# Every second later query tile's probabilities turned by the DMA engines, with another cut of the token chunks

## The chip, the cores and the metric

The kernel runs on one core of a Trainium2 chip. The metric is the time of one execution on the device in microseconds (us); lower is better. Within the core five engines run their own instruction streams side by side: TensorE (PE, matrix products), VectorE (DVE), ScalarE (ACT), GpSimd (POOL) and SyncE (SP, which here only issues DMAs). They meet through semaphores. Each stream runs in order: an instruction that waits holds up all that stands behind it on its engine.

## What is computed

Attention with a threshold over 4 x 8 heads of 576 tokens with 64 values each, then a mixture of four dense experts over all 2304 tokens:

```
scores = (q @ k^T) / sqrt(64)                 # per head, 576 x 576
keep scores >= max(row) - tau, the rest is -1e9
attn   = softmax(scores);  x = attn @ v       # x: 2304 tokens x 512 after the heads are put side by side
p      = domain_probs / sum(domain_probs)
out    = sum over e of  p[:, e] * (relu(x @ w1[e]) @ w2[e])     # w1: 512 x 1024, w2: 1024 x 512, four experts
```

All in 32-bit floats. The kernel keeps that accuracy by splitting each operand into a high part in a rounded format (`fp32r`) and the low remainder, so that each product of the experts takes three matmuls: high by high, high by low, low by high.

## The kernel before

**Units.** The work of attention comes in 144 query tiles of 128 rows, called units `u`. A pair of heads shares its tiles (`Pair`). For one unit PE writes the scores (`s`, lines 782 and 783) into a slot of PSUM, DVE takes the row maximum (`max`, 991) and threshold (`thr`, 995), ACT takes the exponential into the SBUF tile `p` (`exp`, 904), DVE masks and sums (`mask`, 1002) and takes the reciprocal (`rec`, 1007, 1009), and POOL scales (`norm`, 746 and 748). The product with v needs the tile turned, keys on the partitions: PE does five transposes of 128x128 into the PSUM tile `t_ps` (`tr`, line 794), ACT copies them out as the high part `pt_hi` (`phi`, 915), and DVE takes the low part (`plo`, 1014 and 1019). `pv` (821, 823) then multiplies a part of up to 448 columns, some units at once, with v, and ACT, DVE and POOL turn the result into `x_hi` and `x_lo` (`xo`, `xs`, `x_hi`, `x_lo`). The first 24 units (`SOLID`) go another way (`pv32`, 806), with three `p` tiles, and stay as they are. From unit 24 on there are two `p` tiles, taken in turn, and one score slot.

**Chunks.** The 2304 tokens go through the experts in five chunks of 384, 512, 384, 512 and 512. For each chunk and each expert PE does `up` (848 to 850: weights stationary, the chunk's tokens move, as many columns as the chunk has tokens) and `down` (863 to 865: 512 columns for each 128 tokens). Both alternate between two PSUM banks: a group may start when the group two before has been read by ACT and DVE (`hhi` 940 and `hlo` 1042, or `acc` 1055 and 1059). While the experts of chunk c run, the units of chunk c+1 are done in between (`VISITS` lists which tokens of which batch belong to which chunk). The first 24 units have nothing beside them; the last chunk has no units beside it.

**Weights.** Each chunk reads all 64 pieces of weights, 256 KB each (`w_load`, 709), into one of `STAGES` = 4 staging tiles; ACT makes the high part (`whi`, 950), POOL or now and then DVE the low part (`wlo` 760, `wlo_dve` 1036), in a ring of `RING` = 14 pieces that PE frees again.

**Order.** What stands where in each stream is set when the kernel is built: `timeline` gives each step a due time from tables (`ALONE`, `AMONG`, `PLAN`), and `settle` plays the steps through with assumed durations (`TAKES`, `LANDS` for a DMA's landing, `SLACK`), each engine taking the step that is due first of those that can go. That order is then fixed in the streams. All loads and stores stand in one stream, that of SP.

## Time and profile before

| | us |
|---|---|
| median of three runs | 1090.0 (1089.19 to 1090.68) |
| the profiled execution, device time | 1088.7 |
| its span in the profile | 1086.7 |

| engine | busy us | share of the span |
|---|---|---|
| PE | 1061.0 | 98% |
| PEld (weight loads of PE, which overlap it) | 931.5 | 86% |
| DVE | 674.6 | 62% |
| POOL | 629.0 | 58% |
| ACT | 562.2 | 52% |

The device time of the profiled execution is 2.0 us longer than its span, and 1.3 us shorter than the median. Times in rows of the trace count from the span's start. Matmuls overlap in the pipeline, so that the duration written beside one is not what it costs: what one costs is the distance from its start to the next one's. The granted clock is the full one in every stretch.

### The profile page before, as it was taken

The page shows a single profiled execution, that of the slowest core. Times are in us where ns is not written, and L with a number is a line of the kernel's source. Part 1 is how long each engine was busy: PE and PEld are TensorE (multiplying, and loading weights), DVE is VectorE, ACT ScalarE, POOL GpSimd, SP SyncE. Part 2 cuts the span into 40 slices and gives each one's busy share as a digit, 9 for nine tenths or more (in the row PEclk, how much of TensorE's full clock was granted, in tenths as well). Part 3 has the DMA queues.
Part 4 walks back from the last instruction along what each step waited for, and adds up shares of the span by engine and source line. Part 5 has one row for each costly group of instructions (what it writes and reads, how often), then busy time and mean ns, then how long its engine had stood idle before and what let it go on. Part 6 is the DMA issues. An engine that isn't in the chain of part 4 may idle for free.

```text
span 1086.7 us, 17018 instructions
## 1 busy us (share of the span) xinstructions
PE 1061.0 (98%) x5752; PEld 931.5 (86%) x5752; DVE 674.6 (62%) x1505; ACT 562.2 (52%) x990; POOL 629.0 (58%) x659
## 2 busy tenths in 40 slices
PE   5899999999999999999999999999999999999998
PEld 5789899899888888888899999988888888888887
DVE  6988788787887788777777878752122133343331
ACT  6776566666766647566475656644233232242330
POOL 6756576767886748667486867656444342232220
PEclk9999999999999999999999999999999999999999
DMA  6534344445544424223333433333333244233311
GB/s 163 155 111 123 87 123 133 131 128 156 148 148 120 137 57 121 92 85 115 103 124 111 127 115 116 90 100 123 94 110 88 72 123 136 87 107 97 107 58 39
DMA packets 96788, 121.08 MB, mean 111 GB/s; under 512 B 41152, under 2 KB 45248, under 8 KB 96704
## 3 DMA queue, kind: packets, MB, share of 16 engines
q1 hardware_dynamic: 96400, 119.68, 37.0%
q8 instruction: 47, 0.77, 0.3%
q10 hardware_dynamic: 304, 0.33, 0.1%
q14 instruction: 37, 0.30, 0.1%
HBM read 115.25 MB, written 4.72 MB: 110 GB/s over the span
## 4 chain that ended last, share of the span: by engine, by line
PE 92%; DVE 4%; issue 1%; ACT 1%; POOL 1%; DMA 1%; SPq 0%; ACTq 0%; DVEq 0%
PE e_ps L863 12%; PE e_ps L865 12%; PE e_ps L864 12%; PE e_ps L848 12%; PE e_ps L850 12%; PE e_ps L849 12%; PE t_ps L794 6%; PE s_ps L782 3%; PE x_ps L821 3%; PE s_ps L783 3%; PE x_ps L823 3%; PE x_ps L806 1%; DVE p L1002 1%; DVE small L991 1%; DVE q_hl L972 0%
## 5 line engine op out<-in xcount | busy, mean ns | idle before, releaser
L760 POOL TENSOR_TENSOR w_lo<-stage,w_hi 128x512 fp32r<-128x512 f32 x272 | 355.8, 1319 | 275.6 <-ACT w_hi L950 275.3
L950 ACT ACTIVATE w_hi<-stage 128x512 fp32r<-128x512 f32 x320 | 194.1, 625 | 177.3 <-PE e_ps L865 120.6
L848 PE MATMUL e_ps<-x_hi,w_hi 128*128 128x512 f32 (+1 forms) x640 | 241.3, 377 | 0.2 <-DVE h_lo L1042 0.2
L850 PE MATMUL e_ps<-x_hi,w_lo 128*128 128x512 f32 (+1 forms) x640 | 236.2, 369 | 0.0
L849 PE MATMUL e_ps<-x_lo,w_hi 128*128 128x512 f32 (+1 forms) x640 | 235.8, 368 | 0.0
L863 PE MATMUL e_ps<-w_hi,h_hi 128*128 128x512 f32 x576 | 229.8, 399 | 0.0
L865 PE MATMUL e_ps<-w_hi,h_lo 128*128 128x512 f32 x576 | 225.2, 391 | 0.0
L864 PE MATMUL e_ps<-w_lo,h_hi 128*128 128x512 f32 x576 | 224.8, 390 | 0.0
L1042 DVE SCALAR_TENSOR_TENSOR h_lo<-e_ps,h_hi 128x512 fp32r<-128x512 f32 (+1 forms) x160 | 101.8, 636 | 127.1 <-ACT h_hi L940 125.1
L940 ACT ACTIVATE h_hi<-e_ps 128x512 fp32r<-128x512 f32 (+1 forms) x160 | 88.6, 554 | 118.0 <-PE e_ps L850 117.2
L904 ACT ACTIVATE p<-s_ps,small 128x576 f32<-128x576 f32 x132 | 97.4, 738 | 73.2 <-DVE small L991 72.7
L850 PEld LDWEIGHTS e_ps<-x_hi,w_lo 128*128 128x128 f32 x640 | 120.1, 188 | 15.6
L848 PEld LDWEIGHTS e_ps<-x_hi,w_hi 128*128 128x128 f32 x640 | 120.3, 188 | 13.7 <-DVE h_lo L1042 0.4
L849 PEld LDWEIGHTS e_ps<-x_lo,w_hi 128*128 128x128 f32 x640 | 120.4, 188 | 13.3
L865 PEld LDWEIGHTS e_ps<-w_hi,h_lo 128*128 128x128 f32 x576 | 108.1, 188 | 23.8
L864 PEld LDWEIGHTS e_ps<-w_lo,h_hi 128*128 128x128 f32 x576 | 108.4, 188 | 18.6
L1002 DVE SCALAR_TENSOR_TENSOR p<-s_ps,small,p 128x576 f32<-128x576 f32 x132 | 107.7, 816 | 26.4 <-ACT p L904 22.9
L863 PEld LDWEIGHTS e_ps<-w_hi,h_hi 128*128 128x128 f32 x576 | 108.3, 188 | 18.5
L748 POOL TENSOR_SCALAR p<-p,small 128x576 f32<-128x576 f32 x144 | 110.6, 769 | 22.9 <-DVE small L1009 11.5
L991 DVE TENSOR_REDUCE small<-s_ps 128x1 f32<-128x576 f32 x132 | 99.7, 756 | 34.2 <-PE s_ps L783 32.6
L915 ACT ACTIVATE pt_hi<-t_ps 128x640 fp32r<-128x640 f32 x120 | 84.4, 703 | 53.5 <-PE t_ps L794 52.2
L1059 DVE SCALAR_TENSOR_TENSOR acc<-e_ps,prob,acc 128x512 f32<-128x512 f32 x54 | 40.5, 750 | 111.2 <-PE e_ps L865 110.8
(64 smaller groups left out, 1465.0 us busy)
## 6 DMA issues: line engine op xcount, KB each, us to landing
stage<-w SPq DMA_DIRECT2D x320, 256.0 KB, 2.9
k_raw<-kT SPq DMA_DIRECT2D x94, 144.0 KB, 2.8
v_raw<-v SPq DMA_DIRECT2D x40, 128.0 KB, 2.2
out<-acc SPq DMA_DIRECT2D x18, 256.0 KB, 2.0
q_raw<-qT SPq DMA_DIRECT2D x32, 144.0 KB, 2.9
q_raw<-qT SPq DMA_DIRECT2D x16, 96.0 KB, 2.6
v_raw<-v SPq DMA_DIRECT2D x80, 16.0 KB, 2.1
q_raw<-qT SPq DMA_DIRECT2D x16, 80.0 KB, 2.4
```

Source lines behind the costliest of these rows:

```text
L748: gp.tensor_scalar(tile, tile, col(total, u), 1.0, ALU.mult, ALU.mult).then_inc(s_norm, 1)
L760: gp.tensor_tensor(w_lo[:, m % RING, :], stage[:, m % STAGES, :], w_hi[:, m % RING, :], ALU.subtract).then_inc(s_wl, 1)
L848: mm(ps[:, 0:n], w_hi[:, piece, tile], x_hi[:, k, cols], start=k == 0, stop=False)
L849: mm(ps[:, 0:n], w_hi[:, piece, tile], x_lo[:, k, cols], start=False, stop=False)
L850: op = mm(ps[:, 0:n], w_lo[:, piece, tile], x_hi[:, k, cols], start=False, stop=k == KT - 1)
L863: mm(ps, h_hi[:, f, tile], w_hi[:, piece, :], start=f == 0, stop=False)
L864: mm(ps, h_hi[:, f, tile], w_lo[:, piece, :], start=False, stop=False)
L865: op = mm(ps, h_lo[:, f, tile], w_hi[:, piece, :], start=False, stop=f == FT - 1)
L950: run(w_hi[:, m % RING, :], stage[:, m % STAGES, :], copy).then_inc(s_wh, 1)
L991: ve.tensor_reduce(col(neg_m, u), s_slot(u), AX.XY, ALU.max, negate=True).then_inc(s_max, 1)
L1002: ve.scalar_tensor_tensor(out=tile, in0=s_slot(u), scalar=col(thr, u), in1=tile, op0=ALU.is_ge, op1=ALU.mult, accum_out=col(total, u)).the ...
L1042: ve.scalar_tensor_tensor(out=h_lo[:, g.j, c0:c0 + n], in0=e_ps[:, g.bank, 0:n], scalar=0.0, in1=h_hi[:, g.j, c0:c0 + n], op0=ALU.max, op1 ...
```

## The change

Three things change together. Their tables of due times are new as a whole (`ALONE`, `AMONG`, `PLAN`, `SLACK`), so that the streams are ordered anew everywhere.

**Turning by DMA.** From unit 24 on, units with an odd number (`by_dma`; 60 of 120) aren't transposed by PE. ACT copies the upper 16 bits of each value of `p` into one half of the tile `planes` (`p_up`), POOL the lower 16 bits into the other (`p_down`). SP writes both to DRAM (`p_out`, 320 KB, into one of two buffers `rows16`) and reads them back with a transposing DMA of 16-bit elements (`p_in`), which leaves the 32-bit values, turned, in the SBUF tile `turned`. ACT and DVE then make the high and the low part from there (`phi_sent`, `plo_sent`), in place of from `t_ps`. There is one `planes` and one `turned`: `p_up` and `p_down` wait for the `p_out` before, `p_out` for the `p_in` two before, `p_in` for its own `p_out` and the `plo_sent` before.

**Chunks.** 384, 384, 384, 512 and 640 tokens. With 640 tokens each `up` group is cut in two of 320 columns, and the fifth tile of sums lies in `x_sum`. The cut of the units into pairs follows (`VISITS`).

**Room.** To make place for the new tiles `RING` is 13 and `STAGES` 3.

```diff
-RING = 14
-STAGES = 4
+RING = 13
+STAGES = 3
...
-               for n, first in ((384, 0), (512, 384), (384, 896), (512, 1280), (512, 1792)))
-WIDEST = 512
+               for n, first in ((384, 0), (384, 384), (384, 768), (512, 1152), (640, 1664)))
+WIDEST = 640
...
+def by_dma(u):
+
+    return u >= SOLID and u % 2 == 1
...
-LANDS = 2.4
+LANDS = dict(p_out=5.0, p_in=6.0)
...
+        planes = sb("planes", [P, 2, PAD], U16)
+        rows16 = [nc.dram_tensor(f"rows16_{i}", [2 * P, PAD], U16, kind="Internal").ap() for i in range(2)]
+        turned = sb("turned", [P, PAD])
...
+                elif name == "p_out":
+                    u, = x
+                    sp.wait_ge(s_p_up, sent(u))
+                    sp.wait_ge(s_p_down, sent(u))
+                    if sent(u) > 2:
+                        sp.wait_ge(s_p_in, (sent(u) - 2) * 16)
+                    sp.dma_start(rows16[sent(u) % 2].rearrange("(p h) n -> p h n", h=2), planes[:]).then_inc(s_p_out, 16)
+                elif name == "p_in":
+                    u, = x
+                    sp.wait_ge(s_p_out, sent(u) * 16)
+                    if sent(u) > 1:
+                        sp.wait_ge(s_plo_sent, sent(u) - 1)
+                    sp.dma_start_transpose(turned[:].bitcast(U16).rearrange("p (k n) -> p k n", n=2 * P),
+                                           rows16[sent(u) % 2]).then_inc(s_p_in, 16)
...
+                elif name == "p_down":
+                    u, = x
+                    pool.wait_ge(s_norm, u + 1)
+                    if sent(u) > 1:
+                        pool.wait_ge(s_p_out, (sent(u) - 1) * 16)
+                    gp.tensor_copy(planes[:, 0, :], sixteen(u)[:, 0, :]).then_inc(s_p_down, 1)
...
+                    if kept(part.unit) > SOLID:
+                        pe.wait_ge(s_plo, kept(part.unit) - SOLID)
+                    if sent(part.unit):
+                        pe.wait_ge(s_plo_sent, sent(part.unit))
...
+                elif name == "p_up":
+                    u, = x
+                    act.wait_ge(s_norm, u + 1)
+                    if sent(u) > 1:
+                        act.wait_ge(s_p_out, (sent(u) - 1) * 16)
+                    run(planes[:, 1, :], sixteen(u)[:, 1, :], copy).then_inc(s_p_up, 1)
...
+                elif name == "phi_sent":
+                    u, = x
+                    act.wait_ge(s_p_in, sent(u) * 16)
+                    if parts_before(u):
+                        act.wait_ge(s_pv, parts_before(u))
+                    run(pt_hi[:, :, pt_cols(u)], sent_tile, copy).then_inc(s_phi_sent, 1)
...
+                elif name == "plo_sent":
+                    u, = x
+                    dve.wait_ge(s_phi_sent, sent(u))
+                    ve.tensor_tensor(pt_lo[:, :, pt_cols(u)], sent_tile[:, 0:QT - 1, :], pt_hi[:, 0:QT - 1, pt_cols(u)],
+                                     ALU.subtract)
```

SP's stream where it loads the second chunk's weights, before. `q_raw`, `k_raw` and `v_raw` are loads for a head, `stage` a piece of weights:

```order
L679 DMA k_raw<-kT 64x576 x2
L671 DMA q_raw<-qT 64x576 x2
L709 DMA stage<-w 128x512
L695 DMA v_raw<-v 128x4x64
L698 DMA v_raw<-v 64x64 x2
L709 DMA stage<-w 128x512 x4
```

The same stream where it loads the second chunk's weights, now. `rows` is the DRAM buffer `rows16`:

```order
L757 DMA rows_1<-planes 128x1280
L750 DMA stage<-w 128x512
L720 DMA k_raw<-kT 64x576 x2
L712 DMA q_raw<-qT 64x384 x2
L750 DMA stage<-w 128x512
L763 DMA_TRANSPOSE turned<-rows_0 128x5x256
L750 DMA stage<-w 128x512 x2
L757 DMA rows_0<-planes 128x1280
```

Between two pieces of weights there now stands a write to DRAM or a transposing read, about one of each for every four pieces.

ACT's stream in the stage of the third chunk's experts, before. `w_hi` is a piece of weights, `h_hi` the read-out of an `up` group, `pt_hi` the high part of a turned tile:

```order
L950 ACTIVATE w_hi<-stage 128x512
L940 ACTIVATE h_hi<-e_ps 128x384
L904 ACTIVATE p<-s_ps,small 128x576
L915 ACTIVATE pt_hi<-t_ps 128x5x128
L950 ACTIVATE w_hi<-stage 128x512
L940 ACTIVATE h_hi<-e_ps 128x384
```

The same stream and stage now:

```order
L1031 ACTIVATE w_hi<-stage 128x512
L996 ACTIVATE pt_hi<-turned 128x5x128
L1021 ACTIVATE h_hi<-e_ps 128x384
L1031 ACTIVATE w_hi<-stage 128x512
L1002 ACTIVATE x_sum<-x_ps 64x192
L963 ACTIVATE v_hl<-v_raw 128x5x64
L990 ACTIVATE pt_hi<-t_ps 128x5x128
L1021 ACTIVATE h_hi<-e_ps 128x384
L1031 ACTIVATE w_hi<-stage 128x512
L979 ACTIVATE planes<-p 128x640
```

Behind the read of `turned` (L996), which waits for the transposing DMA, and behind the copy into `planes` (L979), which waits for the write to DRAM before, the read-outs of the `up` groups now stand.

## Rows read from the trace of the kernel before

**Rows 1.** The page: TensorE's busy time, and in 40 slices (tenths)
```profile
PE 1061.0 (98%) x5752; PEld 931.5 (86%) x5752; DVE 674.6 (62%) x1505; ACT 562.2 (52%) x990; POOL 629.0 (58%) x659
PE   5899999999999999999999999999999999999998
```
**Rows 2.** Windows, one per chunk: stretch, its us, busy of each engine, clock, DMA share
```profile
83.06:278.37 195.31, 193.77 (x1152) 178.68 (x1151) 156.47 (x359) 124.21 (x230) 136.95 (x152) 1.00 0.44 128
278.37:541.57 263.20, 261.52 (x1448) 225.94 (x1447) 208.34 (x488) 159.33 (x277) 180.49 (x207) 1.00 0.37 111
541.57:735.11 193.54, 193.31 (x1147) 179.34 (x1145) 143.15 (x346) 116.25 (x204) 139.79 (x150) 1.00 0.36 112
735.11:909.19 174.08, 174.08 (x770) 144.14 (x768) 36.71 (x51) 54.53 (x96) 77.78 (x61) 1.00 0.35 103
909.19:1086.00 176.81, 174.24 (x769) 143.96 (x767) 60.80 (x78) 50.53 (x90) 40.26 (x29) 1.00 0.29 88
```
**Rows 3.** Waits of TensorE, 83.06 to 735.11 us: total, times, longest
```profile
PE s_ps L782 <- DVE p L1002: 1.7, 2, 1.5
```
**Rows 4.** The chain that ended last, 541 to 580 us: start, us, what
```profile
541.27 0.55 PE t_ps L794 x5
...
562.24 0.55 PE t_ps L794 x5
```
**Rows 5.** Timeline of TensorE: start and duration in us; first and last of runs
```profile
600.17 0.33 PE L849 MATMUL e_ps<-x_lo,w_hi 128*128 128x384 f32 x1
...
602.10 0.29 PE L782 MATMUL s_ps<-k_hh,q_hl 128*128 128x288 f32 x1
```
**Rows 6.** The same view, a part of `pv` with 320 columns and what follows
```profile
169.27 0.31 PE L821 MATMUL x_ps<-pt_hi,v_hl 128*128 128x320 f32 x1
...
170.60 0.39 PE L863 MATMUL e_ps<-w_hi,h_hi 128*128 128x512 f32 x1
```
**Rows 7.** The same, with 192 columns
```profile
668.07 0.25 PE L821 MATMUL x_ps<-pt_hi,v_hl 128*128 128x192 f32 x1
...
669.05 0.42 PE L863 MATMUL e_ps<-w_hi,h_hi 128*128 128x512 f32 x1
```
**Rows 8.** The same, with 256 columns
```profile
663.04 0.28 PE L821 MATMUL x_ps<-pt_hi,v_hl 128*128 128x256 f32 x1
...
663.99 0.28 PE L821 MATMUL x_ps<-pt_hi,v_hl 128*128 128x256 f32 x1
```
**Rows 9.** Groups by line, POOL, third chunk (541.57 to 735.11): count, busy, mean ns, idle
```profile
L760 POOL TENSOR_TENSOR w_lo<-stage,w_hi 128x512 fp32r<-128x512 f32 x64 | 82.4, 1297 | 21.1 <-ACT w_hi L950 21.0
L748 POOL TENSOR_SCALAR p<-p,small 128x576 f32<-128x576 f32 x35 | 26.3, 752 | 3.3
L746 POOL TENSOR_SCALAR p<-p,small 128x64 f32<-128x64 f32 x35 | 13.0, 371 | 18.7 <-DVE small L1009 18.6
```
**Rows 10.** The same view and stretch, ACT
```profile
L950 ACT ACTIVATE w_hi<-stage 128x512 fp32r<-128x512 f32 x64 | 39.3, 625 | 4.7 <-DMA stage<-w 3.2 <-PE e_ps L865 1.3
L915 ACT ACTIVATE pt_hi<-t_ps 128x640 fp32r<-128x640 f32 x36 | 25.3, 703 | 15.5 <-PE t_ps L794 15.1
L940 ACT ACTIVATE h_hi<-e_ps 128x384 fp32r<-128x384 f32 x32 | 15.6, 489 | 14.1 <-PE e_ps L850 14.1
```
**Rows 11.** The same view and stretch, DVE
```profile
L1014 DVE TENSOR_TENSOR pt_lo<-t_ps,pt_hi 128x512 fp32r<-128x512 f32 x36 | 24.8, 689 | 12.2 <-ACT pt_hi L915 11.8
L1019 DVE TENSOR_TENSOR pt_hi<-t_ps,pt_hi 64x128 fp32r<-64x128 f32 x36 | 10.6, 295 | 0.5
```
**Rows 12.** The page: a DMA queue (packets, MB, share), issues with us to landing
```profile
q1 hardware_dynamic: 96400, 119.68, 37.0%
stage<-w SPq DMA_DIRECT2D x320, 256.0 KB, 2.9
v_raw<-v SPq DMA_DIRECT2D x40, 128.0 KB, 2.2
```
**Rows 13.** Line 709, the loads of weights: time from issue to landing
```profile
DMA to landing us min/median/max: 2.3/2.9/5.5
```

More of the change, by code:

```diff
@@ L99 @@
 TURNS = 2 * len(PAIRS)
-LONE = sum(pair.units for pair in PAIRS if pair.c == 0) + EARLY
 SOLID_PAIRS = sum(pair.solid for pair in PAIRS)
-SOLID = sum(pair.units for pair in PAIRS if pair.solid)
+SOLID = LONE = sum(pair.units for pair in PAIRS if pair.solid)
 PAIRS_TO = [sum(pair.c <= c for pair in PAIRS) for c in range(len(CHUNKS))]
@@ L125, in p_before, with sent, kept, sent_before @@
     return max((i for i in range(u) if p_slot(i) == p_slot(u)), default=None)
+def by_dma(u):
+    return u >= SOLID and u % 2 == 1
+SENT_STEPS = ("p_up", "p_down", "p_out", "p_in", "phi_sent", "plo_sent")
+def sent(u):
+    return sum(by_dma(i) for i in range(u + 1))
+def kept(u):
+    return u + 1 - sent(u)
+def sent_before(u):
+    return max(i for i in range(u) if by_dma(i))
+def kept_before(u):
+    return max((i for i in range(u) if not by_dma(i)), default=None)
 def operands(u):
@@ L275, in timeline @@
         unit(PLAN["first"] + PLAN["period"] * u, u, ALONE)
-    t = PLAN["first"] + PLAN["period"] * (LONE - EARLY) + PLAN["experts"]
+    t = PLAN["first"] + PLAN["period"] * LONE + PLAN["experts"]
     add(PLAN["prob"], "prob", 0)
@@ L360, in takes, with follows @@
     return TAKES[name]
-def follows(name, x, half=2):
-    def whole(kind, u):
-        return (kind, u, halves_of(u)[-1])
+def follows(name, x, part=0):
     if name == "prob":
@@ L392, in follows @@
     if name == "exp":
-        return [("max", x)] + ([whole("tr", p_before(x))] if p_before(x) is not None else [])
+        return [("max", x)] + p_free(x)
     if name == "mask":
@@ L408, in follows @@
     if name == "pv":
-        return [whole("plo", x.unit), ("v_lo", x.turn),
+        return [("plo_sent" if by_dma(u) else "plo", u) for u in (x.unit - 1, x.unit) if u >= SOLID] + [("v_lo", x.turn),
                 ("xs", PARTS[x.index - 2]) if x.index >= 2 else x_low(PAIRS[SOLID_PAIRS - 2 + x.index])]
@@ L444, in follows, with p_free @@
     return [("acc", x)]
+def p_free(u):
+    before = p_before(u)
+    if before is None:
+        return []
+    return [("p_up", before), ("p_down", before)] if by_dma(before) else [("tr", before)]
 def k_low(turn):
@@ L495, in release @@
             awaits[s] -= 1
-            if awaits[s] == 0 and step[1:] != ("slack",) and ENGINE[s[0]] == "PE" and ENGINE[step[0]] != "PE":
+            slack = SLACK.get(s[0])
+            if awaits[s] == 0 and step[1:] != ("slack",) and slack and ENGINE[step[0]] != ENGINE[s[0]]:
                 awaits[s] = 1
                 then[s, "slack"] = [s]
-                landing.append((now + SLACK, len(order), (s, "slack")))
+                landing.append((now + slack, len(order), (s, "slack")))
             elif awaits[s] == 0:
@@ L514, in settle @@
                 order.append((name, step[1:]))
-                landing.append((free[engine] + (LANDS if engine == "SP" else PASSES), len(order), step))
+                landing.append((free[engine] + (LANDS.get(name, 2.4) if engine == "SP" else PASSES), len(order), step))
         now = min([landed[0] for landed in landing] + [t for t in free.values() if t > now])
@@ L785, in _ @@
                 elif name == "tr":
-                    u, half = x
+                    u, = x
                     pe.wait_ge(s_norm, u + 1)
-                    if 0 < u <= SOLID:
-                        pe.wait_ge(s_phi, turned(u - 1))
-                    elif u:
-                        pe.wait_ge(s_plo, low_turned(u - 1, half))
-                    for k in range(QT)[TURNED[half]]:
+                    before = kept_before(u)
+                    if before is not None and before < SOLID:
+                        pe.wait_ge(s_phi, kept(before))
+                    elif before is not None:
+                        pe.wait_ge(s_plo, kept(before) - SOLID)
+                    for k in range(QT):
                         tile = slice(k * P, (k + 1) * P)
@@ L1054, in _ @@
                             dve.wait_ge(s_out, CHUNKS[g.c][2] // P * 16)
-                        ve.tensor_scalar(acc[:, g.j, :], e_ps[:, g.bank, :], weight, None, ALU.mult
+                        ve.tensor_scalar(acc_tile(g.j), e_ps[:, g.bank, :], weight, None, ALU.mult
                                          ).then_inc(s_acc, 1)
```

130 lines of the change are left out of this document (71 added, 59 removed), and 7 rows, old and new, of the table VISITS.

## The prediction

> **What bounds the kernel now.** I read the page first: TensorE is busy 98% of the span, and in 38 of 40 slices 90% or more [rows 1]. Next the windows by chunk, because a mean over the span may hide a stage with another limit: in all four chunks that follow the first 83 us PE is busy for all but 2 us of each [rows 2]. Then PE's waits over 83.06 to 735.11 us, the stretch in which attention runs beside the experts: the longest entry is 1.7 us in total [rows 3]. So what counts is the sum of what PE's instructions cost, as long as nobody makes PE wait. DVE reaches 208 of 263 us and POOL 180 of 263 in the fullest chunk [rows 2]: they have room, but not without end.
>
> **Part 1, what PE no longer does.** 60 units lose their five transposes. In the chain of work that ended last five of them take 0.55 us [rows 4], and the chain has them as PE work with nothing beside them. 60 x 0.55 = -33.0 us.
>
> **Part 2, the other cut of chunks, on PE.** `down` keeps its 1728 matmuls of 512 columns. `up` had 768 matmuls of 384 columns and 1152 of 512; now it has 768 of 320, 1152 of 384 and 384 of 512. Prices are distances between starts: 384 columns 1.93 us over 11 matmuls = 0.175 [rows 5]; 320 columns 1.33 / 9 = 0.148 [rows 6]; 512 columns 174.08 us for the fourth chunk's 768 = 0.227 [rows 2]. Before: 134.4 + 261.5 = 395.9. After: 113.7 + 201.6 + 87.2 = 402.5. That is +6.6 us, the price of 384 more matmuls for the same columns. `pv` swaps 72 matmuls of 320 and 72 of 256 columns for 72 of 384 and 72 of 192: 192 columns 0.98 / 9 = 0.109 [rows 7], 256 columns 0.95 / 8 = 0.119 [rows 8]; 72 x (0.175 + 0.109 - 0.148 - 0.119) = +1.2 us. The scores keep their 640 matmuls. PE's sum: -33.0 + 6.6 + 1.2 = **-25.2 us**.
>
> **Part 3, the turning path, off PE as long as it keeps pace.** Each sent unit costs ACT one more copy of 640 columns (nearest row 0.703 us [rows 10]), POOL one copy (nearest row the scaling of 576 columns, 0.752; at worst like the 512-column subtraction, 1.297 [rows 9]) and SP two issues. None of it is on PE. But there is one `turned` tile, so the sent units go through a loop: the transposing read lands after a time L, `phi_sent` 0.70 [rows 10], `plo_sent` 0.69 + 0.30 [rows 11], then the next read may be issued. That is L + 1.7, and I add 2.0 for four hand-overs and for what stands ahead in the in-order streams of ACT, DVE and SP (an estimate: about one instruction of 0.5 to 0.7 us on each). The loop needs L + 3.7 us.
>
> How long may it take? Chunks one to four took 652.05 us up to 735.11 plus 174.08 [rows 2]. A chunk of 384 costs PE 384 x 0.175 + 288 x 0.227 = 132.6 us for its experts, one of 512 174.1. So attention took 652.05 - 2 x 132.6 - 174.1 = 212.8 us; now it takes 212.8 - 33.0 + 1.2 = 181. The four chunks that carry attention now are 3 x 132.6 + 174.1 + 181 = 753 us of PE work, less some 10 ahead of the first transposing read and 40 behind the last `pv` (174 matmuls stand between it and the fifth chunk). 703 / 60 = **11.7 us of PE work for each sent unit**. The loop keeps pace while L is under 11.7 - 3.7 = 8.0 us.
>
> L is in no row. It moves 320 KB. Low end: a load of 128 KB lands in 2.2 us and one of 256 KB in 2.9 [rows 12]; on that line 320 KB take 3.3. High end: the queue's 96400 packets took 37.0% of 16 engines' span [rows 12], so 0.37 x 16 x 1086.7 / 96400 = 67 ns each; cut at 128 elements of 16 bits, 320 KB are 1280 packets, 80 per engine, 5.3 us, and with 1.5 us for the start of a transfer (the same line at no bytes) 6.8. I take 5.5: the load in 256-byte packets (`v_raw`) shows that small packets alone don't slow a transfer to a multiple, yet this one writes in turned order and queues behind weights, which land as late as 5.5 us themselves [rows 13]. The loop then takes 9.2 of 11.7 us, and what is late next is nothing on PE.
>
> The transfers in the rows are all plain, and none shows what turning costs. The Trainium skill, in "VectorE: DVE Perf Modes", The three transpose paths, gives 1309 ns for one 128x128 block of 16 bits by DMA; ten such blocks in a row would be 13.1 us, an estimate from that figure. "Advanced Engine Details and Errata", X-Bar Transpose, of the same skill says the opposite, that transposing transfers are as fast as others, which would be near my low end.
>
> **Part 4, what queues behind the new waits.** `phi_sent` waits on ACT with `hhi` and `whi` behind it, and PE has two banks for `up`: a late turn reaches PE within two groups, some 4 us, and not only at `pv`. The same holds for `p_up`, which waits for the write before it. This is why I don't cost it at nothing: +2 us for single late turns (between 0 and 10). On SP the transposing read waits for `plo_sent` with weights behind it; the ring of 13 pieces covers that with 13 x 2.8 us of PE work, since (132.6 + 49) / 64 = 2.8 us pass per piece. With three staging tiles a piece may take 3 x 2.8 = 8.5 us from issue to its low part; it needs 2.9 + 0.63 + 1.30 = 4.8 and the issue [rows 9, 10, 12]. The first 83 us have the same units and one piece of weights less, in a new order: 0 +- 2.
>
> **Sum.** -25.2 + 2 = -23 us. The profiled execution's 1088.7 becomes 1065.5, and the median, 1.3 above it, 1090.0 - 23 = **1067 us**.
>
> **Rivals.** *A, the loop is the bound.* If L is above 8.0, each further us costs 60 us: PE does its 11.7 us and waits for the rest. From L = 8.4 the gain is gone; L = 9 gives 1127, L = 10 gives 1187. For it: no row shows a turning transfer, it queues in one ring with four pieces of weights per turn, and `turned` is single. Against it: the plain transfers leave it more than a factor of two. By the 13.1 us of the Trainium skill (same page and section) it would be 5.1 x 60 = 306 us on top, 1373. This is the case on the other side; 0.23.
>
> *B, POOL becomes the bound.* In the third chunk POOL was busy 139.8 of 193.5 us: 82.4 for 64 low parts, 39.3 for 35 scalings, 18.1 for the rest [rows 2, 9]. In the new second chunk, with 182 us of PE work, it has 82.4 + 36 + some 26 (more loads fall there) + 16 copies of 0.75 to 1.3 = 156 to 165 us, 86 to 91%, and part of its idle time are waits on DVE that it can't fill [rows 9]. If it falls behind by 5 to 10 us in each of the second and third chunk, 1077 to 1087, and at the far end no gain at all; 0.15.
>
> *C, the transfer doesn't do what it says,* for instance goes element by element: 163840 pieces would make L hundreds of us and the whole a multiple; 0.02.
>
> **How the numbers follow.** Forecast, PE bound with small losses, 1058 to 1078: 0.60. B: 0.15, of which 0.05 falls within 0.2% of 1090.0 (what a measurement of this kernel can tell from no change) and 0.10 is faster. A: 0.23, nearly all slower, 0.05 of it below 1115. C: 0.02. So faster 0.70, same 0.05, slower 0.25. The range reaches down to 1058, where the losses are nothing and the first stage gains, and up into A until two in ten are left: 1115.
>
> **What would show it.** Right: 420 transposes in the profile, PE at 98%, landing of the transposing read (issue to landing, in the page's DMA part) under 8 us, `phi_sent`'s wait for it in ACT's list short, five chunks of about 180, 180, 180, 208 and 224 us. Wrong by A: ACT's longest wait is for the DMA into `turned`, PE's waits for `h_lo` and `pt_lo` grow, evenly over the four chunks and not in the last. Wrong by B: POOL above 95% in the second and third chunk, ACT and SP waiting for it. The number with most weight is L; after it the 2.0 us of hand-overs.

## The result, and the profile after

The changed kernel takes **1140.8 us** (median of 4 runs, 1138.8 to 1142.2) beside 1090.3 us for the kernel before on the same chip: a ratio of 1.045, 95% interval 1.0434 to 1.0466. That is slower by 50 us, where 1067 us were forecast. Its profiled execution has a span of 1137.1 us.

The page of the kernel after, against [rows 1]: TensorE's busy time, its 40 slices, and the engines on the chain that ended last.
```profile
PE 1059.6 (93%) x5836; PEld 940.1 (83%) x5836; DVE 718.2 (63%) x1537; ACT 601.3 (53%) x1078; POOL 686.9 (60%) x715
...
PE   5989989899989989898989889999999999999998
...
PE 74%; DVE 9%; issue 5%; POOL 4%; ACT 3%; DMA 2%; SPq 1%; ACTq 0%; DVEq 0%; POOLq 0%
```
A slice is 28.4 us. Of the eleven slices that read 8, nine lie between 142 and 682 us, inside the first three chunks. The windows by chunk, against [rows 2] (stretch, its us, then PE, PEld, DVE, ACT and POOL busy, clock, DMA share, GB/s):
```profile
83.81:287.24 203.43, 188.54 (x1072) 168.20 (x1071) 163.44 (x357) 134.25 (x251) 157.63 (x172) 0.99 0.68 179
287.24:493.20 205.96, 187.07 (x999) 167.15 (x998) 152.40 (x324) 124.75 (x220) 158.44 (x167) 0.98 0.62 168
493.20:700.13 206.93, 187.00 (x1029) 165.89 (x1028) 146.21 (x318) 121.93 (x216) 152.68 (x161) 0.99 0.59 162
700.13:911.88 211.75, 209.75 (x1020) 175.31 (x1019) 121.45 (x242) 103.60 (x179) 125.64 (x127) 1.00 0.48 134
911.88:1137.10 225.22, 221.95 (x1249) 202.54 (x1247) 71.21 (x114) 59.81 (x123) 40.63 (x30) 1.00 0.24 73
```
I summed each chunk's matmuls at the prices of [rows 2 and 5 to 8]. The first three chunks took 22.9, 29.1 and 28.8 us more than that sum, the fourth 4.7, the last 2.6 (its last chunk took the kernel before 2.7 more); in the first three chunks of the kernel before the same figure was 3.8, 4.6 and 1.8. So the matmuls cost what was forecast, and 81 us of stalls and of stretches at a lower clock (told at the end) stand between them. The loss is spread over the three chunks in which the work of attention is densest.

Who is waited for, from 83 to 735 us, against [rows 3] (total us, times, longest):
```profile
PE s_ps L843 <- DVE p L1083: 19.9, 16, 3.5
PE x_ps L886 <- issue: 18.2, 25, 2.9
PE t_ps L856 <- DVE pt_hi L1098: 7.9, 6, 3.2
PE e_ps L913 <- DVE h_lo L1128: 3.2, 6, 1.0
```
The largest entry of before was 1.7 us. The scores wait for the masking on VectorE (`p`, L1083) that frees the one score buffer. Where the second row says "issue", the view names no releaser, but the times do: all 25 of these waits of `pv` end 0.10 us after the end of a `plo_sent` (L1106). So PE waits for that subtraction directly, 18.2 us in all. The longest of them, with the POOL instruction beside it (DVE, POOL, PE):
```profile
628.39 1.39 DVE L1106 TENSOR_TENSOR pt_hi<-turned,pt_hi 64x128 fp32r<-64x128 f32 x1
```
```profile
627.84 1.79 POOL L788 TENSOR_TENSOR k_ll<-k_raw,k_hh 128x576 fp32r<-128x576 f32 x1 [0.34 <-ACT k_hh L957]
```
```profile
629.88 0.39 PE L886 MATMUL x_ps<-pt_hi,v_hl 128*128 128x320 f32 x1 [2.90 <-issue]
```
The subtraction takes 1.39 us, and ends 0.15 us behind the POOL instruction.

The turning itself was quick. The line of the transposing read:
```profile
L763 SPq DMA_TRANSPOSE turned<-rows x60: 1253/1338/2309, 92.0 to 857.8; - x60
...
DMA to landing us min/median/max: 3.4/3.8/6.0
```
It lands 3.8 us after its issue (the planes' write after 3.3), and the issue holds SyncE for 1.34 us.

**The longest stall, read in full.** Four engines of the kernel after, around 470 us (start, us, engine, line); first DVE, then POOL, ACT and PE:
```profile
468.99 0.76 DVE L1072 TENSOR_REDUCE small<-s_ps 128x1 f32<-128x576 f32 x1 [0.51 <-PE s_ps L844]
469.78 0.21 DVE L1076 TENSOR_SCALAR small<-small 128x1 f32<-128x1 f32 x1
469.91 1.72 DVE L1102 TENSOR_TENSOR pt_lo<-turned,pt_hi 128x512 fp32r<-128x512 f32 x1
471.65 1.25 DVE L1106 TENSOR_TENSOR pt_hi<-turned,pt_hi 64x128 fp32r<-64x128 f32 x1
472.94 0.82 DVE L1083 SCALAR_TENSOR_TENSOR p<-s_ps,small,p 128x576 f32<-128x576 f32 x1
```
```profile
469.81 2.94 POOL L821 TENSOR_TENSOR w_lo<-stage,w_hi 128x512 fp32r<-128x512 f32 x2
```
```profile
469.78 0.74 ACT L973 ACTIVATE p<-s_ps,small 128x576 f32<-128x576 f32 x1 [0.53 <-DVE small L1072]
```
```profile
473.82 0.61 PE L843 MATMUL s_ps<-k_hh,q_hl 128*128 128x288 f32 x1 [3.48 <-DVE p L1083]
```
The exponential is done at 470.5, and masking could follow. But the two subtractions of `plo_sent` stand ahead of it on DVE, and take 1.72 and 1.25 us where [rows 11] have 0.69 and 0.30. POOL runs two subtractions of weights meanwhile, and the two DVE subtractions end at 471.63 and 472.90, the POOL pair at 472.75. The next unit's scores need the buffer, so PE stands 3.5 us. Not all of this is the subtractions' doing: had the masking begun at 470.5, the scores could have followed at about 471.4 (an estimate from these rows), and PE would still have stood 1.1 us. In `e1` below, which replaces the subtractions, the same wait is 1.2 us.

It is also not typical of the scores. The other three waits of over 2 us before scores are 2.4, 2.7 and 2.5 us (at 168.3, 222.7 and 319.9 us), none has a `plo_sent` between the two units' scores, and `e1` has them at the same three places with 2.8, 2.7 and 2.5 us. There PE's list holds the scores of two units so close together that PE sits out maximum, exponential and masking of the first; `e2`, whose order is another, has no wait at any of these places and no wait for masking above 1.4 us.

The three kinds of subtraction on DVE in the kernel after (min/median/max ns, first and last start), the first two with both operands in SBUF, the third with one in PSUM:
```profile
L1102 DVE TENSOR_TENSOR pt_lo<-turned,pt_hi x60: 671/797/1807, 103.0 to 869.1; 128x512 fp32r<-128x512 f32 x60
```
```profile
L1106 DVE TENSOR_TENSOR pt_hi<-turned,pt_hi x60: 289/709/1429, 104.1 to 869.9; 64x128 fp32r<-64x128 f32 x60
```
```profile
L1094 DVE TENSOR_TENSOR pt_lo<-t_ps,pt_hi x60: 672/692/694, 83.1 to 839.6; 128x512 fp32r<-128x512 f32 x60
```
With PSUM the spread is 22 ns, though 52 of the 60 began beside a running POOL instruction; with two SBUF operands it is 1.1 us. Sorted by whether a POOL instruction was running at their start, 17 of L1102 took 0.68 us on average and 43 took 1.13; of L1106, 20 took 0.29 and 40 took 1.00. This was already to be seen in the kernel before, on a line that I didn't ask for:
```profile
L1036 DVE TENSOR_TENSOR w_lo<-stage,w_hi x48: 672/693/1871, 17.7 to 1054.8; 128x512 fp32r<-128x512 f32 x48
```
The Trainium skill states the rule: by "SBUF — State Buffer", SBUF: two separate sides, a VectorE instruction with two SBUF inputs and a GpSimd instruction that reads SBUF shut each other out for a whole instruction. The traces agree on VectorE's side, by the numbers above. It speaks against this change, and the prediction did not weigh it.

### The profile page after: what moved, and what is told of

Its sections match the earlier page's. It is cut to its first block, busy times and chain, and to the rows that moved or that the text cites. A ratio compares the mean times of both kernels' runs of the same rounds, so it can differ in the third digit from the quotient of the medians.

```text
span 1137.1 us, 17716 instructions
## 1 busy us (share of the span) xinstructions
PE 1059.6 (93%) x5836; PEld 940.1 (83%) x5836; DVE 718.2 (63%) x1537; ACT 601.3 (53%) x1078; POOL 686.9 (60%) x715
## 3 DMA queue, kind: packets, MB, share of 16 engines
q1 hardware_dynamic: 183760, 159.01, 51.1%
## 4 chain that ended last, share of the span: by engine, by line
PE 74%; DVE 9%; issue 5%; POOL 4%; ACT 3%; DMA 2%; SPq 1%; ACTq 0%; DVEq 0%; POOLq 0%
PE e_ps L928 10%; PE e_ps L930 10%; PE e_ps L929 10%; PE e_ps L913 9%; PE e_ps L915 9%; PE e_ps L914 9%; PE t_ps L856 3%; PE s_ps L843 3%; PE x_ps L886 3%; PE s_ps L844 3%; DVE p L1083 2%; PE x_ps L888 2%; POOL w_lo L821 2%; PE x_ps L868 2%; DVE small L1072 2%
## 5 line engine op out<-in xcount | busy, mean ns | idle before, releaser
L913 PE MATMUL e_ps<-x_hi,w_hi 128*128 128x384 f32 (+2 forms) x768 | 261.8, 341 | 3.2 <-DVE h_lo L1128 3.2
L915 PE MATMUL e_ps<-x_hi,w_lo 128*128 128x384 f32 (+2 forms) x768 | 258.3, 336 | 0.0
L914 PE MATMUL e_ps<-x_lo,w_hi 128*128 128x384 f32 (+2 forms) x768 | 257.8, 336 | 0.0
L928 PE MATMUL e_ps<-w_hi,h_hi 128*128 128x512 f32 x576 | 230.4, 400 | 1.9 <-issue 1.8
L930 PE MATMUL e_ps<-w_hi,h_lo 128*128 128x512 f32 x576 | 226.8, 394 | 0.0
L1128 DVE SCALAR_TENSOR_TENSOR h_lo<-e_ps,h_hi 128x384 fp32r<-128x384 f32 (+2 forms) x192 | 106.7, 556 | 98.6 <-ACT h_hi L1021 96.7
L1021 ACT ACTIVATE h_hi<-e_ps 128x384 fp32r<-128x384 f32 (+2 forms) x192 | 93.9, 489 | 118.9 <-PE e_ps L915 117.9
L913 PEld LDWEIGHTS e_ps<-x_hi,w_hi 128*128 128x128 f32 x768 | 144.3, 188 | 10.1 <-DVE h_lo L1128 5.6
L915 PEld LDWEIGHTS e_ps<-x_hi,w_lo 128*128 128x128 f32 x768 | 144.1, 188 | 5.3
L914 PEld LDWEIGHTS e_ps<-x_lo,w_hi 128*128 128x128 f32 x768 | 144.4, 188 | 4.5
L1083 DVE SCALAR_TENSOR_TENSOR p<-s_ps,small,p 128x576 f32<-128x576 f32 x132 | 107.8, 817 | 45.2 <-ACT p L973 41.8
L930 PEld LDWEIGHTS e_ps<-w_hi,h_lo 128*128 128x128 f32 x576 | 109.3, 190 | 23.9
L928 PEld LDWEIGHTS e_ps<-w_hi,h_hi 128*128 128x128 f32 x576 | 109.5, 190 | 23.0 <-issue 4.2
L843 PE MATMUL s_ps<-k_hh,q_hl 128*128 128x288 f32 x296 | 87.8, 313 | 29.6 <-DVE p L1083 21.5
L886 PE MATMUL x_ps<-pt_hi,v_hl 128*128 128x192 f32 (+3 forms) x280 | 79.1, 307 | 19.4 <-issue 19.0
```

Of the source, the lines that this page charges most:

```text
L843: mm(ps[:, c, :], tile, k_hh[turn % 2][:, cols], start=(turn, c0) == uses[0], stop=False)
L886: op = mm(x_ps[:, bank, 0:part.n], tile, pt_hi[:, k, cols], start=k == 0, stop=k == QT - 1)
L913: mm(ps[:, 0:n], w_hi[:, piece, tile], x_hi[:, k, cols], start=k == 0, stop=False)
L914: mm(ps[:, 0:n], w_hi[:, piece, tile], x_lo[:, k, cols], start=False, stop=False)
L915: op = mm(ps[:, 0:n], w_lo[:, piece, tile], x_hi[:, k, cols], start=False, stop=k == KT - 1)
L928: mm(ps, h_hi[:, f, tile], w_hi[:, piece, :], start=f == 0, stop=False)
```

## The experiments

Times are medians of 4 runs (6 for `e5`), ratios against the kernel before on the same chip (1090.6 to 1092.9 us). "Turning" is what the DMA way costs over the same kernel with all units turned by TensorE; by PE's sum it should be -33 us. Where turning is switched off the planner also orders the streams anew, from the same tables. `e1`, `e7`, `e8`, `e9`, `e12`, `e13`, `e17` and `e19` leave out a part of the computation.

**Without turning, and room.** `e2` lets TensorE turn all units (`by_dma` returns `False`) and keeps everything else of the change.

> All units are transposed by TensorE again; chunks of 384, 384, 384, 512, 640, ring of 13, 3 staging tiles and the new tables stay. TensorE's sum against the kernel before: +6.6 for up and +1.2 for pv. If the turning path alone makes the loss: 1096 to 1101. Room theory: the first three chunks stay 25 us each above their matmul sum, 1120 to 1170.

Measured 1113.9 us, 1.0212 [1.0196, 1.0227]. So of the 50 us, 23 come with the rest of the change, and turning costs +26.9 where -33 were due: **60 us are given back**.

```
 e5 (on the kernel before)      e6 (on e2)
-RING = 14                     -STAGES = 3
-STAGES = 4                    +STAGES = 4   (planes and turned left out)
+RING = 13
+STAGES = 3
```


> The kernel before with the ring of 13 pieces and 3 staging tiles of the changed one, nothing else. The second experiment (turning undone, the rest kept) took 1113.9 us, where TensorE's sum gives 1098. Room theory: the smaller room is that difference, so here 1100 to 1110. Table theory (chunks and tables that fit no kernel without turning): within 3 us of 1090.

> The second experiment (all units transposed by TensorE, the new chunks) with 4 staging tiles again, ring still 13. Room theory, the staging tiles: 1098 to 1104. Table theory: stays at 1110 to 1118.

`e5` took 1096.5 us, 1.0054 [1.0035, 1.0073]; `e6` took 1104.6, 1.0126 [1.0113, 1.014]. The smaller room costs 5 to 6 us in the kernel before, and the fourth staging tile alone 9.3 us in the new one (`e2` - `e6`).

**The wait at SBUF.** `e1` replaces the two subtractions of `plo_sent` by one instruction with one SBUF input:
```
-ve.tensor_tensor(pt_lo[...], sent_tile[:, 0:QT - 1, :], pt_hi[...], ALU.subtract)
-ve.tensor_tensor(lo, sent_tile[TAIL:P, QT - 1, :], lo, ALU.subtract).then_inc(s_plo_sent, 1)
+ve.tensor_reduce(spare[:], turned[:], AX.X, ALU.max).then_inc(s_plo_sent, 1)
```


> The low part of the 60 sent units is left out: in place of the two VectorE subtractions with both operands in SBUF (0.98 + 0.79 us in the second chunk's profile, 0.69 + 0.29 us where GpSimd is idle) one reduction of 640 columns from SBUF with one input, about 0.8 us, in the same place of the same order; the low parts there are zero. One memset of some 3 us is added at the start. Port theory (a VectorE instruction with two SBUF operands waits out the GpSimd instruction that runs, and the order was planned with 0.9 us for it): about 0.95 us less per sent unit on VectorE, which waits pass on to TensorE; the time falls by 35 to 60 us, to 1080 to 1105. Order theory (the landing planned at 7.5 us and real at 3.8, all streams fixed to that): falls by less than 10. Room theory (3 staging tiles, 13 pieces, three chunks of 384 columns starve the weights): no change.

Measured 1107.0 us, 1.0161 [1.0144, 1.0178]: 34 us of the 60. That is the largest single effect, and still leaves turning at -7 instead of -33. The reduction takes 0.81 us on average; the two subtractions took 1.77, of which 0.97 is work (0.68 and 0.29 with POOL idle) and 0.8 waiting. So a sixth of what `e1` saves on DVE is not the wait. PE's waits in this run, 83 to 735 us, against the rows of the kernel after:
```profile
PE s_ps L845 <- DVE p L1087: 15.4, 12, 2.8
PE t_ps L858 <- DVE pt_hi L1102: 7.9, 7, 2.9
PE x_ps L888 <- issue: 4.5, 5, 1.6
```
So what goes is above all `pv`'s wait, 18.2 to 4.5 us; the scores' wait falls by 4.5 us only (2.3 us of it in the longest stall), the transposes' not at all.

**Traffic, transfers, copies.** `e7` moves one block of five in both transfers; `e8` copies 128 of 640 columns; `e17` issues no transfer at all.

> The changed kernel with both transfers of each sent unit cut to one of five blocks (64 KB in place of 320), in the same places with the same waits; four fifths of the sent units' turned values are zero, so that part of the computation is left out. All copies and subtractions keep their full size. After the GpSimd port (34 us, first experiment) some 26 us of loss are unexplained. DMA theory (the queue is fuller, weights and heads land later, the transposing issue of 1.3 us holds up SyncE): 1115 to 1128. Otherwise, if only the engines' copies and waits count: 1133 to 1142.

> The changed kernel with the copies into planes cut to 128 of 640 columns on ScalarE and GpSimd (about 0.2 to 0.3 us in place of 0.73 and 0.72); the planes keep zeros elsewhere, so that part of the sent units' values is left out. Transfers and subtractions keep their full size. Theory of the copies (60 x 0.5 us less on two in-order engines, and fewer GpSimd instructions for VectorE to wait out): 1115 to 1130. DMA theory: 1135 to 1141.

> The changed kernel without its 120 transfers: SyncE issues neither the writing of the planes nor the transposing read, and waits for nothing in their place; ScalarE's phi_sent waits for the two plane copies and reads a tile of zeros, so the probabilities of the sent units are left out. Copies, splits, room, chunks, planned order and POOL's load stay. In the trace of the changed kernel SyncE stood 60 us of the stretches with sent units at the issue of the transposing read, waiting for the subtraction before, with the weight loads behind it in its order. Theory of the SyncE queue: what the turning gives back comes largely from there: 1085 to 1112 us. Theory of POOL's load and the port wait alone (they stay): 1128 to 1138 us, little less than with the small transfers (1138.7).

`e7` 1138.8 us, 1.044 [1.0424, 1.0456]; `e8` 1134.6, 1.0387 [1.0361, 1.0413]; `e17` 1138.0, 1.0431 [1.0411, 1.0451]. With the 120 transfers gone the DMA share of q1 falls from 51.1% to 36.4%, and the time by 3 us. **Neither traffic, nor the landing, nor SyncE's queue is the cause.** The copies are worth 6 us.

**How many units.** `e4` sends every fourth unit (`u % 4 == 1`), half as many.

> Only every fourth unit goes the DMA way, 30 in place of 60; all else as in the changed kernel. If each sent unit costs the same (1141 - 1098 + 33 = 76 us over 60 = 1.27 us, less 0.55 of transposes): 1098 + 30 x 0.72 = 1120. If it is a matter of rate (a cycle of 13 us that is too long for 11.7 us of TensorE work), there are now over 20 us for each cycle, the waits go and 1075 to 1090 is left (1098 - 16.5 and small losses).

Measured 1121.5 us, 1.0273 [1.0246, 1.0299]. That is +7.6 over `e2`, where 30 x 0.55 = -16.5 were due: 0.80 us given back for each of 30 units, against 1.0 for each of 60. With twice the time for each turn a loop that is too slow would cost nothing. So it is no limit on the rate; each sent unit has its price.

**The planned order.** `e3` gives the planner the durations that the trace showed; `e9` does it with the edit of `e1`.
```
-p_out=0.6, p_in=1.5, plo_sent=0.9;  LANDS = dict(p_out=5.0, p_in=6.0)
+p_out=0.4, p_in=1.4, plo_sent=1.8;  LANDS = dict(p_out=3.0, p_in=2.5)      (e9: plo_sent=0.8)
```


> The changed kernel with only the planner's durations set to what its profile shows: the transposing read issues in 1.4 and lands 2.5 us later, the write 0.4 and 3.0, the low part of a sent unit takes 1.8 in place of 0.9. The streams are ordered anew, no instruction is added. Order theory: the cycle of a sent unit gets shorter than TensorE's 11.7 us, 1065 to 1105. Port theory: the wait on GpSimd stays (1.77 us), but is planned for; 1100 to 1135. Room theory: within 10 us of 1141.

> The first experiment (low part of sent units left out, one reduction with a single SBUF input in its place, 1107.0 us) with the durations of the third (transposing read 1.4 + 2.5 us, write 0.4 + 3.0) and 0.8 us for the reduction in the planner. If port and order are two separate causes: 34 and 16 us less than 1140.8, 1086 to 1096. If the new order only made room for the wait on the port: 1103 to 1110.

`e3` 1124.9 us, 1.0323 [1.03, 1.0347]; `e9` 1103.8, 1.0121 [1.0105, 1.0138]. The new order wins 16 us with the wait at SBUF and 3 without it. So the order and the wait are not two prices: an order planned for a 0.9 us step stalls when it takes 1.8, and one planned for 1.8 stalls less. Taken in the new order, the wait is worth 21 us (`e3` to `e9`), not 34.

**A better way through.** `e10` splits into two halves of 16 bits ahead of the turning, so the transposing reads land straight in the operand tiles, `phi_sent` and `plo_sent` go away, and the room is that of before; `e11` is the same with TensorE turning. In short, not word for word:
```
-U16 planes, turned, phi_sent, plo_sent;  RING = 13, STAGES = 3
+p_up:   planes[:, 1, 0:SEQ] = bf16(p)              (ACT)
+p_down: planes[:, 0] = p - planes[:, 1]            (POOL)
+p_in:   two transposing reads into pt_hi and pt_lo;  RING = 14, STAGES = 4
```


> A version that goes round the port: high and low part of a sent unit are made before it is turned, as two 16-bit floating-point numbers (ScalarE rounds 576 columns, GpSimd subtracts 512 + 64 columns from SBUF), and two transposing reads write straight into the tiles that pv reads. No ScalarE copy and no VectorE subtraction follows. pt_hi, pt_lo and v_hl are 16-bit for all units, which leaves room for the ring of 14 and 4 staging tiles. The planner has the measured landing times. TensorE's sum is that of the changed kernel, 25 us under the kernel before. If port, order and room were the causes: 1070 to 1090, better than before. If what counts is the latency of the chain through the p tiles or GpSimd's load (some 0.9 us more for each sent unit): 1095 to 1125.

> The control of the run beside it: the same 16-bit tiles, ring 14, 4 staging tiles, new chunks and tables, but TensorE transposes all units. TensorE's sum is 7.8 us over the kernel before. Experiment 6 (ring 13) took 1104.6: here 1098 to 1106. The difference to the run beside it is what the DMA way is worth once nothing follows the turn: -25 if it costs TensorE nothing, and a loss if the chain or GpSimd holds.

`e10` 1128.7 us, 1.0347 [1.0331, 1.0363]; `e11` 1098.2, 1.0059 [1.0042, 1.0075]. `e11` is 7.2 us over the kernel before. That PE's sum for the other cut of chunks is +7.8 makes this look like a confirmation, but it is in part luck: with the 16-bit operands the matmuls of `pv` start 0.083 us apart for 192 columns and 0.163 for 384 (0.111 and 0.174 in the kernel before), some 9 us less in all, an estimate, and PE waits more. Turning costs +30.5 here too, without a two-input subtraction of sent units on DVE. The wait at SBUF was therefore not the whole story. Here POOL has a longer step for each sent unit, and PE's waits show it:
```profile
PE s_ps L847 <- DVE p L1080: 16.0, 15, 2.9
PE e_ps L931 <- issue: 15.6, 13, 3.4
```
All 13 waits of the second row (`down`, 84 to 690 us) end 0.10 us after POOL's low part of a weight piece. In the kernel after the same row has 2 waits and 1.8 us.

**POOL's load.** `e12` and its control `e13` subtract 128 of the 512 columns of the weights' low parts on POOL.
```
-gp.tensor_tensor(w_lo[:, m % RING, :], stage[:, m % STAGES, :], w_hi[:, m % RING, :], ALU.subtract)
+gp.tensor_tensor(w_lo[:, m % RING, 0:P], stage[:, m % STAGES, 0:P], w_hi[:, m % RING, 0:P], ALU.subtract)
```


> The changed kernel with POOL's subtraction of the weights' low parts (w_lo, 1.3 us each) done on 128 of its 512 columns; the other columns of those low parts are zero, so this part of the computation is left out. Everything else, order, copies and transfers, stays. Theory that POOL's load is the root (it was busy in 83 to 90% of each of the three stretches in which units are sent, serves its list in order, and a VectorE subtraction that reads two SBUF tiles takes 1053 ns beside a running POOL instruction rather than 686): POOL loses some 0.9 us of work per piece, the weights' low parts and its copies come on time and the long subtractions become rare; the time falls to 1070 to 1095 us. Theory that the length of the turning cycle itself (issue, landing, two hand-overs, some 13 us per sent unit) is the root, whoever is busy: the cycle barely shortens and the time stays above 1120 us.

> The control of the run before: the same quarter of the weights' low parts, with all probabilities turned by TensorE (chunks, room and tables of the changed kernel). The kernel without turning took 1113.9 us, of which 6 to 9 us came with the smaller room for weights, which a lighter POOL should win back at most: 1100 to 1108 us. What turning by DMA is worth when POOL is light is this run's time less the one before's: +20 to +30 us for the POOL theory, below 0 for the cycle theory.

> The changed kernel with two causes lightened at once: POOL's low parts of the weights on 128 of 512 columns (alone 1109.1 us, 32 less than the changed kernel) and the subtractions of plo_sent, which read two SBUF tiles, replaced by one reduction of the landed tile (alone 1107.0 us, 34 less). Left out: three quarters of the weights' low parts, and the low parts of the sent units' probabilities. If the two are separate prices, they add up: 1072 to 1082 us, and nothing of the 60 us is left over. If they are one (the port wait costs only beside a busy POOL, and a busy POOL only through the port wait): 1100 to 1109 us, and the rest is the transfers and the in-order queues around them.

`e12` 1109.1 us, 1.0163 [1.0148, 1.0178]; `e13` 1110.9, 1.0188 [1.0171, 1.0205]; `e19` (`e12` with the edit of `e1`) 1099.3, 1.0082 [1.0061, 1.0102]. A light POOL is worth 32 us to the changed kernel and 3 to its control. `e12` is between its two expectations, and turning is down to -2. DVE's subtractions in `e12`, from 287 to 493 us (count, busy, mean ns, idle before):
```profile
L1103 DVE TENSOR_TENSOR pt_lo<-turned,pt_hi 128x512 fp32r<-128x512 f32 x17 | 12.8, 755 | 1.4 <-ACT pt_hi L997 1.3
...
L1107 DVE TENSOR_TENSOR pt_hi<-turned,pt_hi 64x128 fp32r<-64x128 f32 x17 | 6.7, 394 | 0.2
```
In the kernel after the means of these two were 981 and 788 ns in that stretch: short POOL instructions shorten the wait. The two causes do not add up: 34 alone, 32 alone, 41.5 together. They are mostly one cause. Left in `e19` is turning at -11.6, some 21 us short of -33. PE's waits there, 84 to 690 us:
```profile
PE s_ps L846 <- DVE p L1088: 15.3, 13, 2.7
PE t_ps L859 <- DVE pt_hi L1103: 7.3, 6, 2.8
```
They are waits of the kernel after (the three of over 2 us before scores have 2.4, 2.7 and 2.5 us here too), at the same places of the program, though DVE now has no subtraction of sent units: scores or transposes that PE's list holds too close behind the scores before them.

**POOL's load in two complete kernels, and the order again.** `e14`, on `e10`, gives every fourth piece's low part to DVE in the first four chunks (`m % 4 == 2`), so far only in the first. `e15` cuts `e10`'s chunks into 384, 640, 640, 640: four passes over the weights, 256 pieces rather than 320. `e20` is `e10` with other tables of due times, and no instruction changed. It has no control of its own with the new tables.
```
-AMONG = dict(load=-10.97, q_hi=-0.1, ... max=1.39, thr=4.48, exp=8.33, mask=10.9, ... pv=15.29, ...
+AMONG = dict(load=-6.15, q_hi=17.51, ... max=-13.51, thr=-106.28, exp=18.39, mask=33.53, ... pv=34.85, ...
```


> The version with 16-bit halves split ahead of the turning (1128.7 us), in which every fourth piece's low parts are subtracted by VectorE in all chunks (so far in none of the first half of each pass outside the last chunks), POOL so has a quarter fewer of its 1.3 us subtractions; complete computation. POOL theory: part of the 30 us over its control is won, 1105 to 1122 us, although VectorE's own subtraction can still wait out a POOL instruction. If POOL's load is not the cause, 1127 to 1135 us, VectorE being later for the probabilities.

> The version with 16-bit halves split ahead of the turning, with chunks of 384, 640, 640 and 640 tokens: four passes over the weights rather than five, so 256 pieces are fetched and split rather than 320, and each piece has more TensorE work (about 13 us of matrix time more in all than the chunks of the kernel before, by the prices of the widths 192 to 512); complete computation. POOL theory: with a fifth fewer pieces POOL's share falls where units are sent, and most of the 33 us of turning that TensorE no longer does is kept: 1071 to 1090 us, perhaps below the kernel before. Cycle theory: the cost of the sent units stays near 60 us: 1115 to 1135 us.

> The version with 16-bit halves split ahead of the turning (1128.7 us; its control with all units turned by TensorE 1098.2), same instructions, with another planned order: the tables of due times (AMONG, PLAN and the entry pv of SLACK) replaced by ones found by trying several thousand on the planner itself, whose own end comes out 2% earlier; complete computation. Theory that the planned order is what keeps the 30 us (in the version before its stalls came once per head, 1.3 to 3.6 us each, at score matmuls placed too soon behind the ones before): a good part goes, 1100 to 1115 us. Theory that the load of POOL (83% busy) and the softmax chain through one score buffer set it under any order: 1122 to 1135 us.

`e14` 1143.6 us, 1.0487 [1.0451, 1.0522]; `e15` 1112.0, 1.0191 [1.0169, 1.0214]; `e20` 1108.9, 1.0159 [1.013, 1.0189]. Less work for POOL at DVE's cost makes it 15 us slower, outside both expectations; fewer pieces win 17, much less than a load theory wants, and outside both expectations; **another order wins 20**. POOL's busy time from 84 to 680 us, first `e10`, then `e20` (busy PE, PEld, DVE, ACT, POOL, clock, DMA share, GB/s):
```profile
84.00:680.00 596.00, 553.32 (x3114) 480.71 (x3113) 409.93 (x969) 360.80 (x650) 494.76 (x570) 0.97 0.65 175
```
```profile
84.00:680.00 596.00, 558.80 (x3194) 487.18 (x3194) 418.21 (x991) 374.29 (x673) 513.16 (x588) 0.99 0.67 180
```
POOL is busier in the faster one, 86% against 83%, and PE's waits for low parts fall from 15.6 to 6.9 us. So POOL's sheer load is not the bound either. That it is the lateness of single steps against what the fixed order allows fits all these runs, but is a reading. A good part of what the order wins is clock: the profiled run of `e10` (1127.9 us) has 44 us at half clock, that of `e20` (1102.1 us) 14, each ahead of its last microseconds; half of that is lost at most (an estimate), 22 and 7 us.

**What is settled, and what is not.** Each pair below is a kernel with and without turning by DMA:

| the pair | with | without | turning (due: -33) |
|---|---|---|---|
| as changed (`e2`) | 1140.8 | 1113.9 | +26.9 |
| no two-input subtraction (`e1`; the control keeps its low parts) | 1107.0 | 1113.9 | -6.9 |
| light POOL (`e12`, `e13`) | 1109.1 | 1110.9 | -1.8 |
| both (`e19`; control `e13`) | 1099.3 | 1110.9 | -11.6 |
| halves ahead of turning (`e10`, `e11`) | 1128.7 | 1098.2 | +30.5 |
| the same, other order (`e20`; `e11` keeps the old order) | 1108.9 | 1098.2 | +10.7 |

Shown: DVE's subtractions of two SBUF tiles, which wait out POOL's instructions and get longer with them, make up about half of the 60 us in the order as planned (34 alone, a few of them for the work that `e1` saves), and reach PE mainly through `pv`; transfers have next to no part; the order has a part of its own, 16 to 20 us by two different edits. Not settled: whether some order would win back what is still missing, 21 us in `e19`. The one score buffer is only argued from the waits to be what makes the chain tight; more buffers were not tried. None of the kernels beats the one before.

Measured against the ranges named before each run: `e3`, `e4`, `e7`, `e9`, `e11`, `e17` and `e20` fell inside one of theirs. `e1`, `e5`, `e6`, `e8`, `e10`, `e13`, `e15` and `e19` missed all of theirs by up to 4 us, `e2` by 6, `e14` by 9 and `e12` by 11. Many so fell between two theories, as they would if no single cause carries the loss.

## Why the prediction was wrong, point by point

- **Part 1 and 2 held.** PE did lose 60 x 5 transposes and gain 384 matmuls, and the distances between starts are those of the prices: 0.147, 0.174 and 0.227 us for 320, 384 and 512 columns in both kernels. The last two chunks of the changed kernel took 4.7 and 2.6 us over the sum. Two readings of [rows 1 and 2] were slips without weight: 37 of 40 slices read 9, not 38, and in the last of the five chunks PE was idle for 2.6 us, not 2.
- **Part 3, the price of `plo_sent`, is the step that failed first.** I took 0.69 + 0.30 from [rows 11], whose first operand is in PSUM. `turned` is in SBUF, and the means over all 60 are near 1.0 and 0.77 us: 1.8 us instead of 1.0, in a step that `pv` waits for directly and on the engine that also frees the score buffer. I should have asked for a row with the same memories as the new instruction, not only the same shape. `w_lo` on DVE (L1036) was one, with a maximum of 1871 ns.
- **Part 3, L, was too high, and harmlessly so.** 5.5 us was taken, 3.8 measured; even the low end's line at 3.3 was nearer. The 13.1 us for ten blocks in a row, the estimate from the Trainium skill's 1309 ns for one ("VectorE: DVE Perf Modes", The three transpose paths), is not borne out here, and "as fast as regular DMAs" (the Trainium skill, "Advanced Engine Details and Errata", X-Bar Transpose) nearly is: 3.8 against 3.3 us for the plain write of the same 320 KB.
- **Part 3, the hand-overs.** 2.0 us were put in. The data lay landed from 3.8 to 9.1 us after the issue, until `phi_sent` began on ACT; another 0.8 passed before `plo_sent` and 0.6 before the next issue: near 7 us, and a period of 13.0 us for a turn. Yet it is no bound: `e17` takes the landing out and changes 3 us. Here such slack says where a step stands in the list, not what it costs.
- **Part 4, the late turns, +2 (0 to 10).** This is the term that was mis-sized most: PE's waits for `plo_sent` alone came to 18.2 us, those of the scores to 19.9. I asked what queues behind `phi_sent`'s wait on ACT, and not what waits for `plo_sent`: `pv` on PE, and behind it on DVE `mask` with the next unit's scores. Nor did I cost the new order itself, which packs scores of two units closer than the chain between them allows; it was assumed to stall no more than the old one. The range's end of 10 had no row behind it.
- **Part 4, the room, costed at nothing.** 4.8 of 8.5 us were to cover a piece with three staging tiles. It cost 5 to 6 us (`e5`) to 9.3 (`e6` to `e2`). The sum used the landing's median and no delay of the low part by POOL's list; [rows 13] had landings of up to 5.5 us. Which of the two it was stays open.
- **Rival A (the loop) did not happen**, by `e4` and `e17`. **Rival B (POOL)** had its busy time right: 156 to 165 us forecast for the second chunk, 158.4 measured. But that is 77% of a chunk that took 206 us, PE hardly waits for POOL itself (1.8 us for low parts of weights, 3.1 for scaled tiles), and `e20` is faster with POOL at 86%. POOL matters here as the other side of DVE's wait, not as a bound; only in `e10`, with more work for it, does PE wait much for its low parts. **Rival C** did not happen.
- **The slow side had a chance of 0.25, nearly all of it for the loop.** What came was no rival of mine. The range reached to 1115 with A's mechanism, and what turning gave back, 60 us, is of a size that no term allowed.

Two rows of the kernel after also answer [rows 9 and 10]. The copies were priced right, 0.70 to 0.75 us forecast (POOL at 493.20 to 700.13 us, then ACT):
```profile
L810 POOL COPY planes<-p 128x640 uint16<-128x640 uint16 x15 | 11.3, 753 | 0.0
```
```profile
L996 ACT ACTIVATE pt_hi<-turned 128x640 fp32r<-128x640 f32 x16 | 11.7, 729 | 0.0
...
L979 ACT ACTIVATE planes<-p 128x640 uint16<-128x640 uint16 x16 | 11.6, 728 | 0.0
```

## What to carry to other kernels

Price a new instruction by a row with its operands in the same memories, and read that row's maximum as well as its mean: here a median of 693 with a maximum of 1871 ns was a wait, not noise. When PE is 98% busy in an order that is written out, work taken off PE is won only if the chains that feed it still come in time; ask of each lengthened step who waits for it directly, what stands behind it on its own engine and which buffer that frees. Where the view names no releaser, compare the wait's end with the ends of the steps that its semaphores name. And run the control first (the same kernel with the feature off): it showed at once that 23 of 50 us had nothing to do with turning.

## What the chip did that was not expected

**A stalled TensorE ran at half its clock afterwards.** Behind the 3.5 us stall above, two stretches of the kernel after, one before and one behind it (the same columns as the windows by chunk):
```profile
466.50:467.50 1.00, 1.00 (x6) 0.75 (x4) 0.95 (x3) 0.85 (x2) 0.69 (x2) 1.00 0.70 254
475.20:476.40 1.20, 1.20 (x4) 0.91 (x4) 0.95 (x2) 1.16 (x2) 0.60 (x2) 0.50 1.14 231
```
The granted clock is 1.00, then 0.50 (2.4 and 1.2 GHz), and matmuls of 512 columns start every 0.43 us rather than 0.23 (L928 to L930, 474.94 to 476.65 us). The kernel after has six such stretches of 3.4 us, five of them in the first three chunks; half of their time, 8.5 us, is what they cost there at most, an estimate. The kernel before has none up to its end. Each of the five begins within 1.2 us of the end of a stall of 1.8 to 3.5 us, but the stalls of 2.4 and 2.7 us at 168.3 and 222.7 us have none behind them. So a stall can cost more than itself. By the same reckoning `e10` lost 22 us this way and `e11` 3.4.

**A transposing transfer is cheap to land and dear to issue:** 320 KB in 3.8 us, but 1.34 us of SyncE for each issue.
